# Delta-rule attention and two expert layers on one core: the first tiles' order written out, keys of tiles 1 and 3 in other banks, first block inverses by VectorE

### What does this kernel compute?

```python
B, H, S, D = 4, 8, 768, 48
k_n = k / (norm(k, axis=-1) + 1e-06)
state = zeros((B, H, D, D))
for t in range(S):
    y[:, :, t] = einsum('bhd,bhde->bhe', q[:, :, t], state)
    v_old = einsum('bhde,bhd->bhe', state, k_n[:, :, t])
    state += beta[:, :, t] * einsum('bhd,bhe->bhde', k_n[:, :, t], v[:, :, t] - v_old)
x = y as (3072 tokens, 384)
x = gate * relu(x @ w1[expert of the token]) @ w2[expert of the token]    # 8 experts, 384 -> 1024 -> 384
out = max(x @ a, x @ b, x @ c) @ w_out                                    # 384 -> 768 -> 384
```

### What does the change do?

An engine's list begins with steps written out (`BEGIN`), and the slots leave these out afterwards. Tiles 1 and 3 have their Tk and KK results in EB instead of FB, which is free until E0(0); the waits for a bank count by bank. The elimination of tiles 0 and 1 and its outputs move from GpSimd to VectorE, behind norm 5, and the start of routing moves behind it. On SP, k(3) and k(4) are issued first, then the small loads and the clearing; block in of tiles 2 and 3 comes ahead of inv out of tiles 0 and 1; and both inv in follow that directly. ScalarE's list is unchanged. The diff, cut:

```diff
+        BEGIN = {
+            "PE": [("Tk", 0), ("Tk", 1), ("KK", 0), ("KK", 1), ("Tk", 2), ("KK", 2), ("Tk", 3), ("KK", 3),
+                   ("Tk", 4), ("KK", 4)],
+            "ACT": [],
+            "DVE": [("sum", 0), ("sum", 1), ("norm", 0), ("sum", 2), ("norm", 1), ("norm", 2), ("K1", 0), ("K0", 0),
+                    ("K1", 1), ("K0", 1), ("sum", 3), ("norm", 3), ("K1", 2), ("K0", 2), ("sum", 4), ("norm", 4),
+                    ("K1", 3), ("K0", 3), ("sum", 5), ("norm", 5), ("first inverse", 0)],
+            "POOL": [("kn", 0), ("kn", 1), ("kn", 2), ("kn", 3), ("N0", 0), ("N1", 0), ("N0", 1), ("N1", 1), ("kn", 4),
+                     ("N0", 2), ("N1", 2), ("kn", 5), ("N0", 3), ("N1", 3)],
+            "SP": [("k", 0), ("k", 1), ("k", 2), ("k", 3), ("k", 4), ("block out", 0), ("k", 5), ("block out", 1), ("k", 6),
+                   ("block in", 1), ("block out", 2), ("k", 7), ("block out", 3), ("block in", 3), ("inv out", 0),
+                   ("inv in", 0), ("inv in", 1)],
+        }
+        OTHER_BANKS = (1, 3)
         def run_attention(engine, step):
+            for what, t in BEGIN[engine]:
+                step(what, t)
             for slot in range(-10, NT + 12):
                 for what, ahead in ORDER[engine]:
                     t = slot + ahead
+                    if (what, t) in BEGIN[engine]:
+                        continue
...
+        def key_banks(t):
+            return EB if t in OTHER_BANKS else FB
...
+        def eliminate(engine, ops, pair, rows_of):
+            g = nb[:, pair % 2]
+            for m in rows_of:
+                n = SB - 1 - m
+                made = ft[:, 0:m * n].rearrange("p (a b) -> p a b", a=m)
+                at = 28 * pair + 2 * (m - 1)
+                need(engine, solve, at)
+                ops.tensor_tensor(made, g[:, 0:m, m:m + 1].to_broadcast([P, m, n]),
+                                  g[:, m:m + 1, m + 1:SB].to_broadcast([P, m, n]), ALU.mult).then_inc(solve, 1)
+                engine.wait_ge(solve, at + 1)
+                ops.tensor_tensor(g[:, 0:m, m + 1:SB], g[:, 0:m, m + 1:SB], made, ALU.add).then_inc(solve, 1)
+        def both_inverses(engine, ops, pair):
...
-                    if t == 2:
-                        sp.wait_ge(zero_ok, 2)
-                        for i in range(2):
-                            sp.dma_start(inverses[i]...).then_inc(clear_in, 16)
-                    if t == 3:
+                    if t == 4:
                         sp.dma_start(wgate...)
...
+                        sp.wait_ge(zero_ok, 2)
+                        for i in range(2):
+                            sp.dma_start(inverses[i]...).then_inc(clear_in, 16)
...
-                if what == "F1" and t % 2 == 1:
+                if what == "F1" and t % 2 == 1 and pair > 0:
...
-                    if t == 4:
-                        start_routing()
+                if what == "first inverse":
+                    dve.wait_ge(block_in[0], 16)
+                    dve.wait_ge(const_ok, 6)
+                    eliminate(dve, nc.vector, 0, range(1, 15))
+                    both_inverses(dve, nc.vector, 0)
+                    start_routing()
...
                 if what == "Tk":
                     pe.wait_ge(kn_ok, t + 1)
-                    need(pe, na_ok[0], begun["KK"])
-                    need(pe, qk_ok[0], begun["KQ"])
+                    need(pe, na_ok[0], keys_in[key_banks(t)])
+                    if key_banks(t) == FB:
+                        need(pe, qk_ok[0], begun["KQ"])
...
                 if what in ("E0", "E1"):
...
+                    if t == 0:
+                        pe.wait_ge(na_ok[g], max(OTHER_BANKS) + 1)
```

More of the change, by code:

```diff
@@ L501, in delta_moe_kernel @@
         by_e = lambda x: x.rearrange("p (e k) -> p e k", e=E)
+        eye3 = eye.rearrange("p (r c) -> p r c", r=SB)
+        def eliminate(engine, ops, pair, rows_of):
[10 more added lines that the diff above has]
+        def both_inverses(engine, ops, pair):
+            engine.wait_ge(solve, 28 * (pair + 1))
+            if pair >= 2:
+                engine.wait_ge(inv_out[pair % 2], P // SB * 16 * (pair // 2))
+            g = nb[:, pair % 2]
+            ops.tensor_tensor(fo[:, pair % 2, 0], g.rearrange("p r c -> p c r"), eye3, ALU.add).then_inc(fo_ok, 1)
+            ops.tensor_tensor(fo[:, pair % 2, 1], g, eye3, ALU.add).then_inc(fo_ok, 1)
         def route(engine, ops, c, n):
@@ L619, in step @@
                                          modality_id.bitcast(i32).rearrange("(b c p w) -> b p c w", b=B, p=P, w=2)[b]).then_inc(small_in, 16)
+                        sp.wait_ge(zero_ok, 2)
+                        for i in range(2):
+                            sp.dma_start(inverses[i].rearrange("p a h x c -> p a (h x c)"),
+                                         zeros.unsqueeze(1).to_broadcast([P, 2, 2 * H * P])).then_inc(clear_in, 16)
                 if what == "block out":
@@ L703, in _ @@
             pool.wait_ge(const_ok, 6)
[L704 to L718, removed]
             def step(what, t):
@@ L735, in step @@
                                             ALU.subtract).then_inc(nlo_ok[g], 1)
-                if what == "F1" and t % 2 == 1:
+                if what == "F1" and t % 2 == 1 and pair > 0:
                     pool.wait_ge(block_in[pair % 2], 16 * (pair // 2 + 1))
[L738 to L746, removed]
+                    eliminate(pool, nc.gpsimd, pair, range(1, 8))
+                if what == "F2" and t % 2 == 1 and pair > 0:
+                    eliminate(pool, nc.gpsimd, pair, range(8, 15))
+                    both_inverses(pool, nc.gpsimd, pair)
                 if what == "R":
@@ L1097, in step @@
                     for r in range(G):
-                        last = nc.vector.scalar_tensor_tensor(na[:, t % 2, g, r, :], cols(bank(FB[g]))[:, r, :],
+                        last = nc.vector.scalar_tensor_tensor(na[:, t % 2, g, r, :], cols(bank(key_banks(t)[g]))[:, r, :],
                                                               of_head(t, 2 * r + g), negup, ALU.mult, ALU.mult)
@@ L1385, in step @@
                     pe.wait_ge(kn_ok, t + 1)
-                    need(pe, na_ok[0], begun["KK"])
-                    need(pe, qk_ok[0], begun["KQ"])
+                    need(pe, na_ok[0], keys_in[key_banks(t)])
+                    if key_banks(t) == FB:
+                        need(pe, qk_ok[0], begun["KQ"])
                     for r in range(PAIRS):
-                        last = nc.tensor.transpose(cols(bank(FB[0]))[:, r, :],
+                        last = nc.tensor.transpose(cols(bank(key_banks(t)[0]))[:, r, :],
                                                    kn[:, t % KD, 2 * r:2 * r + 2, :].rearrange("p x d -> p (x d)"), id32[:, :])
@@ L1393, in step @@
                     pe.wait_ge(q_in[t % 2], 16 * (t // 2 + 1))
[L1394 removed]
+                    need(pe, na_ok[1], keys_in[FB])
                     need(pe, qk_ok[1], begun["KQ"])
@@ L1402, in step @@
                     pe.wait_ge(tk_ok, t + 1)
[L1403 to L1407, removed]
+                    need(pe, na_ok[1], keys_in[key_banks(t)])
+                    if key_banks(t) == FB:
+                        need(pe, tk_ok, turned_in[FB])
+                        need(pe, tq_ok, begun["Tq"])
+                        for g in (0, 1):
+                            need(pe, qk_ok[g], begun["KQ"])
                     for r in range(PAIRS):
@@ L1410, in step @@
                             kh = kT[HP * g:HP * g + HP, t % KD, r, :]
-                            last = nc.tensor.matmul(cols(bank(FB[g]))[:, r, :], kh, kh, start=True, stop=True)
+                            last = nc.tensor.matmul(cols(bank(key_banks(t)[g]))[:, r, :], kh, kh, start=True, stop=True)
                             if r == PAIRS - 1:
@@ L1548, in step @@
                         last.then_inc(cum_mm, 1)
-            begun = {"Tk": 0, "Tq": 0, "KK": 0, "KQ": 0}
+            begun = {"Tq": 0, "KQ": 0}
+            turned_in, keys_in = {FB: 0, EB: 0}, {FB: 0, EB: 0}
             def counted(what, t):
@@ L1555, in counted @@
                     begun[what] += 1
+                if what == "Tk":
+                    turned_in[key_banks(t)] = t + 1
+                if what == "KK":
+                    keys_in[key_banks(t)] = t + 1
             run_attention("PE", counted)
```

9 lines of the change are left out of this document (3 added, 6 removed).

### What did one profiled run look like?

How to read it: one execution, slowest core, us unless ns; L and a number is a source line. 1 busy time by engine, 2 the same in 40 slices (tenths; PEclk the granted TensorE clock), 3 DMA queues, 4 the chain that set the end, 5 groups by cost and what they waited for, 6 DMA issues and landing times.

```text
span 1039.6 us, 29225 instructions
## 1 busy us (share of the span) xinstructions
PE 904.9 (87%) x10418; PEld 672.7 (65%) x10418; DVE 680.5 (65%) x1651; ACT 482.7 (46%) x1080; POOL 277.8 (27%) x677
## 2 busy tenths in 40 slices
PE   3238889889887988829899999998999999999998
PEld 2238878878787887828777777776645454545544
DVE  5436797989889887747897988965752434233222
ACT  3124556666666654515854837634632222323212
POOL 2644345775757764410000000001101010100000
PEclk9998998999999999959999999999999999999999
DMA  6466566555443434039626638377501010101000
GB/s 162 76 175 179 118 182 128 132 134 103 118 88 61 100 84 108 33 115 305 243 93 201 246 121 265 148 216 266 208 5 61 1 61 1 61 8 53 15 16 30
DMA packets 214805, 122.69 MB, mean 118 GB/s; under 512 B 161648, under 2 KB 199536, under 8 KB 214672
## 3 DMA queue, kind: packets, MB, share of 16 engines
q1 hardware_dynamic: 136368, 68.41, 22.9%
q10 hardware_dynamic: 75232, 43.07, 15.3%
q0 software_dynamic: 3072, 9.44, 2.8%
HBM read 69.63 MB, written 26.87 MB: 93 GB/s over the span
## 4 chain that ended last, share of the span: by engine, by line
PE 48%; DVE 17%; issue 8%; POOL 8%; SPq 6%; DMA 5%; DVEq 4%; ACT 3%; ACTq 0%; another core or an unknown queue 0%; POOLq 0%
PE psum L1657 20%; PE psum L1676 7%; DVE arena L1160 3%; PE psum L1592 3%; SPq L648 3%; DMA arena<-blocks 3%; DVE arena L1241 3%; POOL arena L718 3%; POOL arena L715 3%; PE psum L1605 2%; SPq L629 2%; DVE arena L1253 2%; DVE arena L1231 2%; DVEq L1246 2%; PE psum L1411 2%
## 5 line engine op out<-in xcount | busy, mean ns | idle before, releaser
L1657 PE MATMUL psum<-arena 128*128 128x512 f16 x972 | 212.4, 379 | 0.4 <-DVE arena L1304 0.4
L1657 PEld LDWEIGHTS psum<-arena 128*128 128x128 f16 x972 | 95.0, 98 | 112.5 <-DVE arena L1304 0.8
L1592 PE MATMUL psum<-arena 128*128 128x128 f16 x2232 | 147.2, 221 | 9.9 <-DVE arena L1241 3.8
L1592 PEld LDWEIGHTS psum<-arena 128*128 128x128 f16 x2232 | 133.7, 99 | 30.0 <-DVE arena L1241 8.9
L1605 PE MATMUL psum<-arena 128*128 x744 | 142.1, 327 | 5.3 <-DVE arena L1231 3.7
L777 POOL DMA_INDIRECT arena<-y_sorted,arena x24 | 22.7, 947 | 459.7 <-PE psum L1592 286.3
L1350 DVE SCALAR_TENSOR_TENSOR arena<-psum,arena 128x512 f32<-128x512 f32 x36 | 27.0, 751 | 141.7 <-PE psum L1657 141.7
L842 ACT ACTIVATE arena<-psum 128x256 f16<-128x256 f32 x144 | 52.2, 379 | 104.8 <-PE psum L1437 104.1
L1605 PEld LDWEIGHTS psum<-arena 128*128 128x128 f16 x744 | 68.5, 98 | 38.9 <-issue 8.3
L965 ACT ACTIVATE arena<-psum 128x256 f16<-128x256 f32 x124 | 47.2, 380 | 91.0 <-PE psum L1592 88.7
L1160 DVE SCALAR_TENSOR_TENSOR arena<-arena 128x384 f16<-128x384 f32 x128 | 76.9, 642 | 3.6 <-ACT arena L801 3.4
(11 more groups left out here) (232 smaller groups left out, 1829.9 us busy)
## 6 DMA issues: line engine op xcount, KB each, us to landing
arena<-arena SPq DMA_DIRECT2D x62, 384.0 KB, 3.4
arena<-in_moe_w_dram ACTq DMA_DIRECT2D x57, 384.0 KB, 4.1
arena<-inverses SPq DMA_DIRECT2D x24, 512.0 KB, 5.5
arena<-in_moe_w_dram SPq DMA_DIRECT2D x16, 384.0 KB, 4.4
y_sorted<-arena ACTq DMA_DIRECT2D x31, 192.0 KB, 3.6
x_sorted<-arena SPq DMA_DIRECT2D x7, 768.0 KB, 5.5
arena<-in_k_dram SPq DMA_DIRECT2D x24, 192.0 KB, 3.3
arena<-in_v_dram ACTq DMA_DIRECT2D x24, 192.0 KB, 3.4
```

The source lines that it names most:

```text
L1592: last = nc.tensor.matmul(psum[:, n % 2, fc * P:fc * P + P], w1[:, at:at + P], xT16[:, s, y, kc * P:kc * P + P], start=(i == 0), stop=(i = ...
L1657: last = nc.tensor.matmul(psum[:, 2 + 3 * (f % 2) + m, :], up_weight(w, m, kc, f), x16[:, par, kc, x, :], start=(i == 0), stop=(i == len(t ...
```

### What were the times without the change?

| | us |
|---|---|
| median of 3 runs | 1035.54 |
| these runs | 1035.27, 1035.54, 1040.17 |
| profiled execution | 1041.44 |
| its span | 1039.6 |
| busy: PE, DVE, ACT, POOL | 904.9, 680.5, 482.7, 277.8 |
| mean granted TensorE clock | 0.969 |

### What was predicted before the run?

Bound: the start-up's block-inverse loop through the sync engine's queue and GpSimd. Third block load and TensorE's room both gave -6, so 1041.44 to 1035.4 profiled; with the profile 5.9 above the runs' median, 1029.4 us, range 1022 to 1036.5.

### Did it help?

Run time went down by 0.64%.

The changed kernel takes **1026.38 us** (median of 17 runs, 1021.67 to 1030.74), the kernel before, measured beside it, 1032.76 (17 runs, 1027.65 to 1040.17): a ratio of **0.9936**, interval 0.9913 to 0.9959, or 6.6 us less. In a later pair it was 0.9947, interval 0.9916 to 0.9977. Forecast were 6 us less and 1029.4. The 3.0 us between 1029.4 and 1026.38 are mostly the starting point: the forecast began at a median of three runs, 1035.54, which is 2.8 above the median of all 17.

A forecast was written before the change was run, and what follows sets the result against it.

The forecast's parts named there:

- P40(0): TensorE's first product with the first inverse: forecast at 58.7 us, 2.9 earlier, taking 5.3 us from the inverse loads.
- Bound: Start-up: block inverses through sync engine's queue and GpSimd, 28 to 32 us a tile pair; a shift reaches the end whole.
- hand-over to TensorE at 157 us: Chain of waits: at 157.29 us it passes from the inverse loop to TensorE, whose own work bounds afterwards.
- Keys: Start-up key products and VectorE's reads of them: tile 1's reads directly follow tile 0's, gaining 3.1 us; tile 3's end at 34.2.
- Queue: Sync engine: moved small loads cost nothing, through at about 14.7 us; first block load goes at 27.4, gaining about one microsecond.
- Inverse: First elimination on VectorE: 7.4 us of work from 36, 3 us held by GpSimd, ready at 46.3, 3.2 later than before.
- GpSimd: Its second elimination, waiting through ScalarE's root for VectorE's sum 6, starts about 52.3 us though data are there at 45.
- Third block load: Sync engine's load for the third pair of tiles: forecast at 79.5 us, 6.0 earlier.
- K(5): VectorE's eight reads of tile 5's key products: forecast to end at 73.5 us, when block out 5 starts.
- More: Rival: steps unheld, inverse ready near 43 us, its first product at 55; gain 9 to 13, about 1025 us; chance 0.20.
- Absorbed: Rival: TensorE's room is gone or VectorE is late on tile 5's keys; gain 0 to 3, about 1034 us; chance 0.23.
- it slows: Rival: first elimination held longer on VectorE, 16 us instead of 10 or more; about 1041 us; slower than before, chance 0.07.

The follow-up runs named there:

- third block load ahead of weights: Changed kernel with VectorE's inverse ahead of sum 5, plus the third block load and what it needs queued ahead of expert weights and zeroing; ratio 0.9923.
- zeroing early too: The kernel with the third block load ahead of the weights, plus three of eight zeroing transfers issued early, behind k(7); 0.9908 (1022.6 us), again 0.9853 (1017.79 us).
- delay: Changed kernel with 30 fills of 128x384 ahead of VectorE's first inverse, results unchanged; ratio 1.0100 to the kernel before.
- before, loads ahead: Kernel before, with the first pair's two inverse loads directly behind its stores, ahead of block out 3 and its loads; ratio 0.9966.

### Why was the prediction right?

Over all versions, the time goes with the place of the fourth block load. Set against the mean of the two traces of before (117.5), in us, with the ratio's difference at 1033 us (uncertain by some 3):

| version | 3rd block load | 4th block load | time |
|---|---|---|---|
| changed | -4.5 | -5.3 | -6.6 |
| inverse ahead of sum 5 | -7.6 | -6.6 | -8.0 |
| inverse on GpSimd | -6.1 | -7.1 | -6.5 |
| sync order of before | +2.2 | +2.9 | -0.7 |
| keys in FB | -1.2 | -0.8 | -1.7 |
| third block load ahead of weights | -11.8 | -8.2 | -8.0 |
| zeroing early too (first measurement) | -9.4 | -9.6 | -9.5 |
| zeroing early too (second measurement) | -9.6 | -7.9 | -15.2 |
| small loads as before | -4.4 | -3.9 | -4.5 |
| delay | +8.9 | +9.1 | +10.3 |
| before, loads ahead | -1.6 | -1.8 | -3.5 |

(For the changed kernel the mean of its two traces stands in the middle columns.) A straight line through these and the point of before has a slope of 1.08 and a correlation of 0.93 for the fourth load, 1.01 and 0.93 for the third. Two rows weigh heavily: without the second measurement of the last version, the one that lies far off, it is 0.98 and 0.97 for the fourth load; without the delay, 0.96 and 0.86. So about one microsecond there is one microsecond at the end, with single versions up to 4 us off and one 7. The line does not say which step sets the end: P40(0) gives 1.10 and 0.89 (1.01 and 0.95 without that second measurement), because nearly all edits shift it together with the block loads. The one that moved them apart, the loads ahead in the kernel before (P40(0) 6.6 earlier, the fourth load 1.8), came out between the two, at 3.5.

Step by step. *Bound*: the start-up's inverse loop, carried whole to the end: shown by the delay. The hand-over to TensorE at 157 us is not borne out: the chain of the kernel after stays with the block loads (144.54, 176.44), that of its second trace turns to TensorE at 150.75, and the second trace of before goes on with block loads at 150.87 and 183.79. So "after which TensorE's own work bounds" fits two of the four traces; that a shift of the start reaches the end whole is shown by the delay and not by this reading. *Keys*: K(0) at 16.02 to K(1)'s end at 20.2 (forecast 16.05 to 20.3), K(2) at 27.4 (27.3), K(3) at 33.9 (34.2). *Queue*: first block load at 28.12 (27.4), small loads through at 11.95 (14.7) and free. *Inverse*: started at 36.5 (36), held, ready at 45.6 (46.3). The steps alone are 0.14 to 0.22 us, and two of them with the end of norm 5 were held, about 2.5 us for 3. *P40(0)*: 56.95 (58.7), as the load went 0.7 earlier and took 4.3 us and not 5.3. *GpSimd*: its second elimination starts at 50.79 (52.3). *Third block load*: 80.80 (79.5), 4.75 earlier (6.0).

Here is the term that was mis-sized. I had K(5) set block out 5, at 73.5. K(5) was done at 72.0, but the queue came to block out 5 only at 74.62. Between the first inverse loads and the second stores stand four weight loads, k loads and zeroing, and I priced them at the issue times of before, 3 us to block out 4 and the second stores at 63.4 in 5.6 us. They took longer: one weight load's issue 2.97 us where others take 0.58, second stores from 67.12 and in 7.40 us. The earlier trace rows has no such crowd. In the windows 60 to 65 and 65 to 70 us the DMA share, as the profile counts it, is 1.21 and 1.10 here, and 0.11 and 0.58 in the run with the third block load ahead of the weights. In that run, and in both traces with the zeroing early too, the second stores take 5.32 us; in the seven traces that keep this order it is 6.61 to 8.00. So these transfers are what held the stores; that they do it by being still under way is my reading. And the GpSimd wait that I had seen (N1(3) behind ScalarE's root 6, 11 us of idle) delayed nothing, as the queue got to these stores 5 us after the second elimination's end at 61.9.

How much of the hit is luck: P40(0) was 1.75 us earlier than forecast and the queue behind it late, so that the third block load gained 4.5 instead of 6.0 and the fourth 5.3; with some 2.4 us of uncertainty on the 6.6, the trace and the time agree, but the 6 itself is not confirmed to the microsecond.

*The rivals.* "More" did not come about, though its start did: P40(0) is early enough, and the queue kept it. "Absorbed" and "it slows" are out for this kernel. The rule of the Trainium skill, SBUF — State Buffer, section "SBUF: two separate sides", is borne out on VectorE's side: 0.18 us alone, 0.85 and 1.09 beside GpSimd passes of 0.83 and 1.15, each ending with them, none when the elimination stood where GpSimd is idle. That GpSimd's passes wait for VectorE's steps in turn is not seen: they keep 0.83 and 1.15 us.

### What carries over to other kernels?

Where a start-up loop runs through one DMA queue, count the issues that stand between a store and the load that waits for it: taking back their order cost 5.9 of the 6.6 us, while moving the elimination to another engine was worth nothing that could be measured. Move an operation for its place in the order, not for its speed: 7.4 us on the quick engine behind the norm was later than 11 us on the slow one that started at once. And large transfers taken out of a critical stretch hold the next one if they are left in a lump; spread over idle time they cost less, though not nothing.

### What did the runs show that I had not expected?

The granted TensorE clock in the beginning differs between versions. Windows of the kernel after: stretch, its length, busy time of PE, PEld, DVE, ACT, POOL, granted clock, DMA share, GB/s.

```profile
35.00:50.00 15.00, 2.08 (x16) 1.81 (x16) 13.69 (x55) 2.37 (x6) 3.42 (x4) 0.50 0.30 45
50.00:60.00 10.00, 1.61 (x20) 1.14 (x20) 1.66 (x6) 1.20 (x4) 7.93 (x28) 0.50 0.72 195
```

The same of the kernel with the third block load ahead of the weights:

```profile
35.00:50.00 15.00, 2.08 (x16) 1.82 (x16) 13.41 (x55) 2.98 (x7) 3.11 (x3) 1.00 0.39 55
50.00:60.00 10.00, 3.91 (x43) 3.38 (x44) 3.10 (x10) 2.16 (x5) 8.01 (x27) 1.00 0.85 192
```

In the first TensorE is granted half (1.2 GHz), in the second full speed (2.4 GHz), with the same busy time in the 15 us before. The idle stretch ahead of P40(0) does not explain it: it is 18.61 us long in the kernel after, and 18.62 us in the one with all keys in FB, which is granted full speed:

```profile
50.00:60.00 10.00, 0.00 (x0) 0.00 (x0) 4.30 (x15) 0.73 (x2) 5.50 (x18) 1.00 0.44 78
```

The trace of the third block load ahead of the weights is also the odd one of its kernel: its mean granted clock is 0.978, and 0.942 to 0.965 in the other eleven executions. What goes with the lower clock is the keys of tiles 1 and 3 in other banks: of the ten traces of such versions nine are at 0.50 to 0.55 from 35 to 50 us, and the mean clock over the whole span is some 0.95 (0.945 to 0.970 in the changed kernel's runs); with all keys in FB it is 1.00 there and 0.965 to 0.978 over the span, as in the kernel before. What in that change lowers it is open.

What it costs can be read from the changed kernel's two traces. From 60 to 77 us the first is granted 0.50 and the second 0.79, and from P40(0) to K(5) they take 12.9 and 11.1 us, so 1.8 us. The forecast had no such term. But here these 1.8 us do not reach the block loads: the queue sets the third one, which is at 80.80 in the trace with the late K(5) and at 81.93 in the other.
